# Hashed attention with two expert layers: row maxima kept negated, and two moves in TensorE's order

### What does this kernel compute?

```python
q_bits = (np.einsum('bhsd,dk->bhsk', q, proj) > 0)      # k_bits the same way
mask = q_bucket[:, :, :, None] == k_bucket[:, :, None, :]
scores = scale * np.matmul(q, k.transpose(0, 1, 3, 2))
scores = np.where(mask, scores, -1000000000.0)
scores = scores - np.max(scores, axis=-1, keepdims=True)
attn = np.exp(scores)
attn = attn / (np.sum(attn, axis=-1, keepdims=True) + 1e-09)
x = np.matmul(attn, v)
...
x = _moe_ref(x=x, ...)        # top-1 of 8 experts with a capacity, relu
return _moe2_ref(x=x, ...)    # (h * relu6(h + 3) / 6) @ w_out
```

### Which lines change?

The row maxima are stored negated, in `negrow`, beside a second column that holds MASK / 2 throughout, set once at the start. `minus_max` was two `tensor_scalar` passes (maximum with -MASK / 2, times -1) and a subtraction; it becomes three row minima over the pair of columns (one in full precision, one rounded to the high part, one negated and rounded) and a row sum of two. In TensorE's order, `cross(h, 1)` goes ahead of `turn_max`, and `values(0)` goes between `max_tile` 0 and 1.

```diff
-        rowmax = at("rowmax", [P, 2, C], F32)
-        negmax = at("negmax", [P, 2, C], F32)
+        negrow = at("negrow", [P, 2, C, 2], F32)
+        max_pair = at("max_pair", [P, C, 2], F32)
...
             def take_max(h, c):
                 dve.wait_ge(max_scores, h.i * C + (c + 1))
-                v.reduce_max(rowmax[:, h.side, c:c + 1], score_ps[c % 2][:, 0:S], AX.X).then_inc(max_taken, 1)
+                v.tensor_reduce(negrow[:, h.side, c, 0:1], score_ps[c % 2][:, 0:S], AX.X, ALU.max, negate=True).then_inc(max_taken, 1)
...
             def minus_max(h):
                 dve.wait_ge(max_taken, h.i * C + C)
                 dve.wait_ge(prep_full, h.i * 3 + 2)
-                v.tensor_scalar(negmax[:, h.side, :], rowmax[:, h.side, :], -MASK / 2, -1.0, ALU.max, ALU.mult)
-                v.tensor_scalar(negmax_hl[:, :, 0], rowmax[:, h.side, :], -MASK / 2, -1.0, ALU.max, ALU.mult).then_inc(m_step, 1)
+                v.tensor_reduce(max_pair[:, :, 0], negrow[:, h.side, :, :], AX.X, ALU.min)
+                v.tensor_reduce(negmax_hl[:, :, 0], negrow[:, h.side, :, :], AX.X, ALU.min)
+                v.tensor_reduce(max_pair[:, :, 1].bitcast(F32R), negrow[:, h.side, :, :], AX.X, ALU.min, negate=True).then_inc(m_step, 1)
                 dve.wait_ge(m_step, h.i + 1)
-                v.tensor_tensor(negmax_hl[:, :, 1], negmax[:, h.side, :], negmax_hl[:, :, 0].bitcast(F32),
-                                ALU.subtract).then_inc(negmax_ready, 1)
+                with nc.allow_low_precision(reason="the sum of two is what the first part leaves of the maximum"):
+                    v.tensor_reduce(negmax_hl[:, :, 1], max_pair[:, :, :], AX.X, ALU.add).then_inc(negmax_ready, 1)
...
             def find_alone(h):
-                v.tensor_scalar(alone[:, h.side, :], rowmax[:, h.side, :], -MASK / 2, None, ALU.is_lt).then_inc(f_step, 1)
+                v.tensor_scalar(alone[:, h.side, :], negrow[:, h.side, :, 0], MASK / 2, None, ALU.is_gt).then_inc(f_step, 1)
...
             places()
+            step(v.tensor_scalar(negrow[:, :, :, 1], zeros[:, 0:2 * C].rearrange("p (a c) -> p a c", a=2), MASK / 2, None, ALU.add))
...
                 max_tile(h, 0, first)
+                values(0)
                 max_tile(h, 1, first)
-                values(0)
                 prepare(turn_qk, second=first)
...
                 cross(h, 0, last)
+                cross(h, 1, last)
                 turn_max(h, first, last)
-                cross(h, 1, last)
                 if not first:
                     turn_back(h.prev())
                 direct(h, 0, last)
```

### What does the profiler show before the change?

The page is one execution under the profiler, slowest core; times in us unless marked ns, Lnnn a source line. Parts: engine busy times, 40 slices in busy tenths (PEclk is TensorE's granted clock), DMA queues, the critical chain, the costliest instruction groups (busy, mean ns, idle before and its releaser), DMA issues.

```text
span 777.6 us, 11949 instructions
## 1 busy us (share of the span) xinstructions
PE 733.5 (94%) x4460; PEld 622.2 (80%) x4460; DVE 445.8 (57%) x771; ACT 345.8 (44%) x535; POOL 214.3 (28%) x187
## 2 busy tenths in 40 slices
PE   4899999999999987699999999999999999999996
PEld 3677777777777765699999999978888888888885
DVE  5667767777788778576666667843442223222221
ACT  2455555666655654145544445633343223232222
POOL 3246666556666661521100100000001100020002
PEclk9999999999999999599999999999999999999999
DMA  5774444444454302765557744530000100010001
GB/s 114 198 201 104 113 108 118 112 113 99 111 118 100 95 10 51 256 206 194 185 218 243 241 166 169 205 114 1 0 1 15 40 1 1 0 55 1 0 1 54
DMA packets 67482, 80.34 MB, mean 103 GB/s; under 512 B 41660, under 2 KB 44756, under 8 KB 66932
## 3 DMA queue, kind: packets, MB, share of 16 engines
q1 hardware_dynamic: 62420, 69.33, 30.5%
q0 software_dynamic: 2240, 7.34, 3.0%
q10 hardware_dynamic: 2784, 3.18, 1.2%
HBM read 56.53 MB, written 9.45 MB: 85 GB/s over the span
## 4 chain that ended last, share of the span: by engine, by line
PE 80%; DVE 9%; issue 5%; ACT 3%; DMA 2%; POOL 1%; SPq 0%; POOLq 0%; DVEq 0%; ACTq 0%
PE score_ps L1572 11%; PE score_ps L1574 11%; PE score_ps L1573 11%; PE out_pair L1572 7%; PE out_pair L1574 7%; PE out_pair L1573 7%; PE score_ps L1393 4%; PE out_pair L1467 3%; PE prep_ps L1379 2%; PE out_pair L1446 2%; DVE rowmax L1002 2%; PE out_pair L1448 2%; PE score_ps L1430 2%; PE out_pair L1447 2%; ACT probs L777 2%
## 5 line engine op out<-in xcount | busy, mean ns | idle before, releaser
L682 POOL TENSOR_TENSOR probs_lo<-probs,probs_hi 128x768 fp32r<-128x768 f32 x60 | 109.1, 1851 | 101.3 <-ACT probs_hi L781 101.3
L1333 DVE SCALAR_TENSOR_TENSOR y_all<-y_all,out_pair 128x512 f32<-128x512 f32 x48 | 33.0, 688 | 137.9 <-ACT y_all L915 137.9
L1210 DVE TENSOR_TENSOR w_lo<-w_raw,w_hi 128x1024 fp32r<-128x1024 f32 x74 | 90.2, 1221 | 20.0 <-ACT w_hi L791 20.0
L1002 DVE TENSOR_REDUCE rowmax<-score_ps 128x1 f32<-128x768 f32 x96 | 88.7, 951 | 15.4 <-PE score_ps L1393 14.9
L915 ACT ACTIVATE y_all<-out_pair,three 128x512 f32<-128x512 f32 x48 | 33.1, 690 | 139.2 <-PE out_pair L1574 139.2
L751 POOL DMA_INDIRECT out<-y_all,target_i x12 | 11.9, 990 | 289.0 <-ACT y_all L930 287.1
L1572 PE MATMUL out_pair<-yT_hi,w_hi 128*128 128x512 f32 x192 | 74.8, 390 | 1.7 <-issue 1.7
L1572 PE MATMUL score_ps<-w_hi,h_hi 128*128 128x512 f32 x192 | 75.0, 391 | 1.0 <-DVE h_lo L1340 1.0
L791 ACT ACTIVATE w_hi<-w_raw 128x1024 fp32r<-128x1024 f32 x74 | 75.3, 1053 | 0.4 <-issue 0.4
L1574 PE MATMUL score_ps<-w_hi,h_lo 128*128 128x512 f32 x192 | 74.7, 389 | 0.0
L1573 PE MATMUL score_ps<-w_lo,h_hi 128*128 128x512 f32 x192 | 74.7, 389 | 0.0
(11 more groups left out here) (226 smaller groups left out, 1708.2 us busy)
## 6 DMA issues: line engine op xcount, KB each, us to landing
w_raw<-in_moe_w SPq DMA_DIRECT2D x32, 1024.0 KB, 7.5
w_raw<-in_moe_w_in SPq DMA_DIRECT2D x4, 1024.0 KB, 5.9
w_raw<-in_moe_w_out SPq DMA_DIRECT2D x4, 1024.0 KB, 7.4
qk_raw<-in_q SPq DMA_DIRECT2D x16, 192.0 KB, 3.5
qk_raw<-in_k SPq DMA_DIRECT2D x16, 192.0 KB, 3.5
v_raw<-in_v SPq DMA_DIRECT2D x16, 192.0 KB, 2.4
k_pair<-q_ext SPq DMA_DIRECT2D x16, 192.0 KB, 3.0
k_pair<-qk_lo SPq DMA_DIRECT2D x16, 192.0 KB, 3.3
```

The source lines that it names most:

```text
L682: g.tensor_tensor(probs_lo[:, kc, 0:S], probs[:, kc, 0:S], probs_hi[:, kc, 0:S].bitcast(F32), ALU.subtract).then_inc(lo_done_p, 1)
L1002: v.reduce_max(rowmax[:, h.side, c:c + 1], score_ps[c % 2][:, 0:S], AX.X).then_inc(max_taken, 1)
L1210: return v.tensor_tensor(w_lo[side][:, cols], w_raw[side][:, cols], w_hi[side][:, cols].bitcast(F32), ALU.subtract)
```

### What were the times without the change?

| | |
|---|---|
| time, median of 3 runs | 782.94 us (781.27 to 783.44) |
| the profiled execution | 779.55 us, span 777.6 us |
| TensorE (PE) busy | 733.5 us, 94% |
| VectorE (DVE) busy | 445.8 us, 57% |
| ScalarE (ACT) busy | 345.8 us, 44% |
| GpSimd (POOL) busy | 214.3 us, 28% |
| mean granted clock of TensorE | 0.985 |
| chain that ended last | PE 80%, DVE 9%, issue 5%, ACT 3%, DMA 2%, POOL 1% |

### What did the forecast say?

In the stage of the heads TensorE's order was taken as the bound, with VectorE's row maxima level with it. From 782.9 us, 7.2 for the wait and 1.0 for the value products gave about 774.7 us, range 770.0 to 780.0.

### Faster or slower?

The kernel needs nearly the same time, 0.41% less.

| | before | after |
|---|---|---|
| time, median of 6 runs each | 781.19 us (780.94 to 783.44) | 778.02 us (776.14 to 780.03) |
| ratio | | 0.9959, 95% interval 0.9941 to 0.9978 |
| the profiled execution, span | 779.55 us, 777.6 us | 780.03 us, 778.0 us |
| TensorE busy | 733.5 us, 94% | 735.6 us, 95% |
| VectorE busy | 445.8 us | 439.0 us |

The change is 3.2 us faster (0.4%), where 8.2 us were forecast. The two profiled executions lie at opposite ends of their kernels' runs (under the lowest of the six before, the slowest of the six after), so their spans hide the gain. Distances between heads inside the traces show it.

A forecast was written before the change was run, and what follows sets the result against it.

The forecast's parts named there:

- The wait ahead of the turning of the maxima: At the end of a head's maxima, TensorE stands 0.49 us for the negated maxima; the change removes this wait.
- The slow pass: L1007, a VectorE pass over six columns after the last maximum, takes 0.75 us, seemingly held by GpSimd's L661.
- The four passes: Four row reductions after the last maximum, if not held, take 0.6 us, so the maxima are ready near 166.3.
- What the wait was worth: In each head a wait of 0.45 us goes: 6.3 us over 14 heads, 7.2 over 16.
- what the heads gain does reach the end: After the heads, the routing follows them, so their gain should reach the end of the kernel.
- Two parts, one wait: Reductions make maxima ready near 166.3 while TensorE makes the second cross product; together they remove 0.45 us a head.
- The value products between two query tiles: Between tiles 0 and 1 they fill a short wait for the exps, much lost at the last value product; 1 us in all.
- The sum: For the whole kernel, 782.9 - 7.2 - 1.0, about 774.7 us.
- The forecast's way to be slower: Tile 1's maximum starts later and reductions are held like L1007: negated maxima 0.25 us later a head, 787 us; slower 0.04.

### Why the forecast of 8.2 us held in direction and missed in size

- **The wait ahead of the turning of the maxima.** The forecast saw TensorE stand 0.49 us in a head for the negated maxima and took it away. Right: after the change the wait is gone in every head but the first, where 0.13 us is left. (The forecast let TensorE finish the first cross product at about 166.4 us; the trace has 166.48, which changes nothing.) The slow pass was rightly read as held by GpSimd, too. A `tensor_scalar` over 128x6 took 0.75 us and ended 0.03 us after GpSimd's blend, and 0.17 us in the first head, where GpSimd had no instruction beside it; a reduction of 128x12 beside the same blend takes 0.17 us. The Trainium skill, "SBUF — State Buffer", section "Who interferes with whom", says that on trn2 a `tensor_scalar` can take the port pair that VectorE shares with GpSimd, so that one of the two engines is blocked meanwhile, and that a `tensor_reduce` never contends for it. The trace agrees, with 0.75 and 0.17 us. The four passes took 0.64 us from the last maximum, against 0.6 estimated.

- **What the wait was worth: the first step that failed, in size.** The forecast priced it at 0.45 us in each of 16 heads, 7.2 us. Its rows had 14 such waits, 6.3 us; of the two heads that it added, the second has no such wait in the trace before. A steady head (from one output copy on ScalarE to the next), in which TensorE had waited 0.51 us, became 0.40 us shorter, 17.07 instead of 17.47, and over the 14 steps from the first head's output copy to the fifteenth's the kernels with the reductions alone or with the second cross product ahead alone gained 4.1 and 4.0 us; in whole runs they were 5.0 and 5.3 us faster, each within about 1.8 us, so what the heads gain does reach the end, as the forecast had it. Two things made it less. The first is that not all heads are steady ones. Eight steady heads gave 3.2 us with the whole change; the head with the routing of the first half on VectorE gave nothing (17.60 us before, 17.59 with the reductions alone), and the first two steps nearly nothing (18.28 us with the reductions alone against 18.16 before, 17.09 against 17.19). The second is that TensorE's order isn't the only bound: the loop of a head runs through all engines. After the change it is GpSimd's four splits of the probabilities (7.25 us), from their end to the output copy on ScalarE (1.37), from there to the start of the turning back (1.12), the turning back up to the scores (1.57), and over exps and high parts to the next splits (5.76): 17.07 us, just the distance measured. Before, the same five are 7.26, 1.39, 1.56, 1.48 and 5.76, or 17.45, from these rows of the timeline before (the second is the output copy, the third its turning back, the fourth the scores):

```profile
157.52 7.26 POOL L682 TENSOR_TENSOR probs_lo<-probs,probs_hi 128x768 fp32r<-128x768 f32 x4 [5.37 <-ACT probs_hi L781]
166.17 0.81 ACT L785 ACTIVATE out_T<-out_pair 65x768 f32<-65x768 f32 x1 [4.94 <-PE out_pair L1448]
167.73 1.46 PE L1467 MATMUL out_pair<-back,out_T 65*128 x12
169.21 0.94 PE L1430 MATMUL score_ps<-q_ext,k_ext 98*128 98x512 f32 x4
174.97 1.84 POOL L682 TENSOR_TENSOR probs_lo<-probs,probs_hi 128x768 fp32r<-128x768 f32 x1 [5.40 <-ACT probs_hi L781]
```

All the gain is in the piece from the output copy to the turning back, 1.56 to 1.12 us. ScalarE's two copies need the 1.12: it is 1.11 to 1.12 us in every steady head with the whole change, with the reductions alone and with the value products put back (1.17 to 1.20 with the second cross product ahead alone, where 0.17 us of the wait is left). So nothing more that makes the maxima earlier can shorten a head. With the turning back released by the first copy instead of the second, the piece was 0.95 us and a head took 16.92 us, so the copies were the limit. That GpSimd's splits are a leg of the loop is read from these rows; no run changed them. The chain of work that ended last fits this handover: GpSimd's share is 1% before and 14% after.

- **Two parts, one wait.** The forecast had them as one gain of 0.45 us, which was right: the reductions alone give 17.09 us a head, the second cross product ahead of the turning alone 17.11, both together 17.09. Either would have done.

- **The value products between two query tiles: the second step that failed, a gain of 1 us in the forecast, none in the runs.** With this move alone the kernel took 780.9 us against 780.7 before, ratio 1.0013 (0.9999 to 1.0027), and 0.14 us more over the 14 steps. The forecast saw that the last value product waits for GpSimd's splits and that this takes much of the gain back. In steady heads nearly all of it is lost: the move alone gives 0.05 us a head, and as good as nothing on top of the other parts (17.07 against 17.09). With the move alone the last maximum did end earlier, 0.67 to 0.85 us ahead of the output copy instead of 0.46 to 0.53, but one of the two `tensor_scalar` passes then took 0.93 to 0.98 us beside GpSimd's blend, and TensorE still waited 0.48 us a head for the negated maxima (0.51 before). The forecast missed what stands in the second head: ScalarE waits there for the raw weights of the first expert, ahead of the high parts. In the three kernels with the move and this wait it lasted 1.7 to 2.1 us, in the four without the move 1.0 to 1.2; TensorE's stop behind it was 1.3 to 1.8 us against 0.4 to 0.6. This cost 0.67 us in the kernel with the move alone, and 2.1 us in the whole change, where the granted clock fell to half, 1.2 GHz, right after TensorE's stop of 1.8 us, and its matmuls over 512 columns took 0.63 instead of 0.39 us until about 60 us. The fall does not come with every such stop: with the turning back released by the first copy, TensorE stopped for 1.65 us, the granted clock stayed at 1.00 and the step took 18.92 us. By that some 1.2 of the 2.1 us are the fall, an estimate (20.29 less 18.92, less the 0.15 that a head gains by the earlier release), and one profile doesn't show how often the whole change has it. The move also costs 0.2 us in the step with the routing (17.82 to 17.86 us in all kernels that have it, 17.59 to 17.63 in all that don't).

- **The sum.** The main cause of the small gain is that the wait was worth less than its length: where 7.2 us were forecast for it, its removal gave 4.0 to 4.1 us over the 14 steps, as the output's copies and GpSimd's splits close the loop of a head at 17.07 us. On top of that the move of the value products, forecast at 1 us more, gave back 1.9 in the profiled execution, the slowest of six (243.85 against 241.91 us with the products put back, and 245.90 before). With only ScalarE's wait for the weights set behind the high parts, the whole change took 775.0 us, 5.7 us under before, against 3.2 us without that. Both gains in whole runs carry about 1.5 us of uncertainty to each side, so the 2.5 us between them are shown in direction and, by the first step (20.29 to 17.06 us), in place, but not in size.

- **The other side.** The forecast's way to be slower (the reductions held by GpSimd as well, so that the maxima come later) did not come about: each took 0.15 to 0.17 us.

What stays open. Why the weights land later with the move: the first of the two loads is started 0.7 to 1.1 us ahead of the first output copy in all kernels, but ScalarE was released 10.3 to 10.5 us after that with the move and 9.6 to 9.8 us without. And the granted clock: in all six profiles with shorter heads it was 0.91 from 500 to 520 us, behind a stop of TensorE of 2.0 to 2.4 us, and 1.00 in the profile before (a stop of 1.7 us) and in that of the move alone (2.1 us). From the last head's output copy to the end, the profiles with the fall took 475.2 to 476.7 us, the two without it 474.3 and 475.1. But over all executions the mean granted clock was 0.977 to 0.986 in the changed kernels and 0.978 to 0.986 in the kernel before, so that the fall belongs to the change isn't shown.

### What carries over to other kernels?

A wait on the bounding engine is worth only the distance to the next path that closes the same loop: before pricing it, add up the cycle through the other engines, here from one head's GpSimd splits to the next, 17.47 us with the wait and 17.07 us without it. Where two edits pay for the same wait, as here, either one can give the whole gain, and a further reordering that shows no gain in a steady iteration can still cost in the odd one, where a load or another stage's work shares the order. And a wait for data should stand right before its first use, not before unrelated work of the same engine: moving one such wait took one head from 20.3 to 17.1 us, the clock that fell behind it included.

### What did the runs show of the hardware that was not expected?

At the start the granted clock doesn't tell the speed. In the profile before it reads 1.00 from 25 to 35 us, and in the profile after 0.66; yet both have matmuls at the slow rate there, 0.84 us for a pair of 512 and 256 columns, until 31 us before and 32.5 us after, and the pair takes 0.52 us from then on. Two lines of TensorE's timeline before show the step:

```profile
30.33 0.84 PE L1422 MATMUL score_ps<-qk_lo,k_pair 128*128 128x512 f32 x2
31.41 0.52 PE L1422 MATMUL score_ps<-qk_lo,k_pair 128*128 128x512 f32 x2
```

So 0.985 and 0.977 as means don't compare the two executions by their difference: part of it is this stretch, in which both ran at the same speed.
